# One kernel, one chip: attend moved directly behind the scores, and the PSUM banks dealt out anew

## What was changed

- `attend(G-2)` is done directly behind `scores(G)` in a pair (from pair 1 on); before, `attend(G-1)` stood at the end of the pair.
- The up blocks have bank 4 alone from F = 2 on; `up(F)` waits from F = 3 for `front(F-1)` instead of `front(F-2)`. Bank 5 is used by attend's output (from group 10) and by the turned q and k (from group 12), which therefore wait for low_x(G-2).
- The scores of a group wait for the copies of the probabilities of group G-2; turn_probs no longer waits for copy_qk.
- In a pair on ACT, round_x(G-2) comes behind front(F+3); on DVE, low_x(G-2) comes behind reduces(G).
- Group 9 (the tenth): round_x(9) stands before front(2), low_x(9) between angle(0) and angle(1).

The diff, without the lines of the general path that only rename a bank:

```diff
@@ banks
-        T_BANK, GEN_BANK = 6, 7
+        GEN_BANK, GEN_T_BANK = 7, 6
         def out_bank(G):
-            return 7 if G < AHEAD - 1 else 6
+            return 7 if G < AHEAD - 1 else 5
+
+        def turn_bank(G):
+            return 6 if G <= AHEAD else 5
         def hidden_bank(F):
-            return 2 + F if F < 2 else 4 + F % 2
+            return 2 + F if F < 2 else 4
@@ PE, up
-                if F >= 4:
-                    pe.wait_ge(h_copied, F - 1)
+                if F >= 3:
+                    pe.wait_ge(h_copied, F)
@@ PE, transpose_qk
                 if G > AHEAD:
-                    pe.wait_ge(scores_biased, 4 * (G - 1) + 2)
+                    pe.wait_ge(x_lo_ready, G - 2)
@@ PE, scores
-                if G >= AHEAD:
+                if G == AHEAD:
                     pe.wait_ge(x_lo_ready, G - 1)
+                if G > AHEAD:
+                    for s in probsT_copied:
+                        pe.wait_ge(s, G - 1)
@@ PE, turn_probs
                 if G >= AHEAD - 1:
-                    pe.wait_ge(qkT_copied, min(G + 3, GROUPS))
                     pe.wait_ge(scores_biased, 4 * min(G + 2, GROUPS))
                 if G == GROUPS - 1:
-                    pe.wait_ge(x_lo_ready, G)
+                    for s in probsT_copied:
+                        pe.wait_ge(s, G)
@@ PE, pair
                 if window and G < GROUPS:
                     scores(G)
+                if window and 0 < p and G - 2 < GROUPS:
+                    attend(G - 2)
                 down(F, window)
@@
                 down(F + 1, window)
-                if window and G - 1 < GROUPS:
-                    attend(G - 1)
@@ ACT, pair
-                if window and G - 2 < GROUPS:
-                    round_x(G - 2)
                 if F + 3 < STEPS_ALL:
                     front(F + 3)
+                if window and p > 0 and G - 2 < GROUPS:
+                    round_x(G - 2)
@@ ACT, before pair 0
                 front(1)
+                round_x(AHEAD - 2)
                 front(2)
@@ DVE, pair
-                if window and G - 2 < GROUPS:
-                    low_x(G - 2)
                 if F + 2 < STEPS:
                     angle(F + 2)
                 if window and G < GROUPS:
                     reduces(G)
+                if window and p > 0 and G - 2 < GROUPS:
+                    low_x(G - 2)
@@ DVE, before pair 0
-                for F in range(2):
-                    angle(F)
+                angle(0)
+                low_x(AHEAD - 2)
+                angle(1)
```

More of the change, by code:

```diff
@@ L587, in transpose_qk @@
                 if G > AHEAD:
-                    pe.wait_ge(scores_biased, 4 * (G - 1) + 2)
+                    pe.wait_ge(x_lo_ready, G - 2)
                 for n in range(4):
-                    last = pe.transpose(psum[:, T_BANK, P * n:P * n + P], raw[:, G % 3, n // 2, n % 2], ident[:])
+                    last = pe.transpose(psum[:, turn_bank(G), P * n:P * n + P], raw[:, G % 3, n // 2, n % 2], ident[:])
                 last.then_inc(qk_transposed, 1)
@@ L699, in each @@
                             i, t = divmod(4 * r + n, T)
-                            last = pe.transpose(psum[:, T_BANK, P * n:P * n + P], gen_raw[:, i, t], ident[:])
+                            last = pe.transpose(psum[:, GEN_T_BANK, P * n:P * n + P], gen_raw[:, i, t], ident[:])
                         last.then_inc(gen_transposed, 1)
@@ L752, in copy_qk @@
                 ends = kq[:, j, BACK:Q_AT + 2 * P].rearrange("p (a n) -> p a n", a=2)[:, :, GLOB:]
-                last = act.copy(ends, psum[:, T_BANK].rearrange("p (a n) -> p a n", a=2))
+                last = act.copy(ends, psum[:, turn_bank(G)].rearrange("p (a n) -> p a n", a=2))
                 if r == 0:
                     last = act.copy(kq[:, j].rearrange("p (a n) -> p a n", a=2)[:, :, 0:GLOB],
-                                    psum[:, T_BANK, None, 0:GLOB].to_broadcast((P, 2, GLOB)))
+                                    psum[:, turn_bank(G), None, 0:GLOB].to_broadcast((P, 2, GLOB)))
                 last.then_inc(qkT_copied, 1)
@@ L1099, in each @@
                         dve.wait_ge(gen_transposed, 3 * (PAIRS * b + j) + r + 1)
-                        dve.tensor_copy(gen_qkT[:, 4 * P * r:4 * P * (r + 1)], psum[:, T_BANK]).then_inc(gen_qkT_copied, 1)
+                        dve.tensor_copy(gen_qkT[:, 4 * P * r:4 * P * (r + 1)], psum[:, GEN_T_BANK]).then_inc(gen_qkT_copied, 1)
                 def unit(b, j, h, t, n):
```

## The program it belongs to

```python
scores = scale * q @ k.T + bias          # bias falls with the distance, by a slope per head
keep   = (key < n_global) | (0 <= query - key < n_local)     # 8 and 96 here
a      = softmax(where(keep, scores, -1e9));  attn = a @ v
x      = attn as (3072, 512)
h = x @ w_in;   x = (h * cos(h)) @ w_out                     # layer 1
h = relu(x @ w2_in);  out = (h * h) @ w2_out                 # layer 2
```

## Where the time went without the edit

| | |
|---|---|
| median of three runs | 1276.25 us (1275.69 to 1276.31) |
| profiled execution | 1276.14 us, span 1274.3 us |
| PE busy | 1245.1 us (98% of the span), 6240 instructions |
| PEld busy | 993.8 us (78%) |
| DVE, ACT, POOL busy | 701.5 (55%), 563.7 (44%), 621.1 us (49%) |
| granted clock, mean | 0.993 |
| DMA | 118.80 MB, 93 GB/s |

### One profiled run, no edit

One profiled execution on the slowest core, in us unless ns is written; L12 is line 12 of the kernel. 1 busy time (PEld: TensorE's weight loads), 2 busy tenths in 40 slices (PEclk: granted clock), 3 DMA queues, 4 the chain that ended last, 5 costly groups with the idle time before them and its releaser, 6 DMA issues.

```text
span 1274.3 us, 18119 instructions
## 1 busy us (share of the span) xinstructions
PE 1245.1 (98%) x6240; PEld 993.8 (78%) x6240; DVE 701.5 (55%) x1434; ACT 563.7 (44%) x1164; POOL 621.1 (49%) x687
## 2 busy tenths in 40 slices
PE   5789999999999999999999999999999999999998
PEld 4667777777777777777788888888888888888887
DVE  6568777677777777777788932323233223222222
ACT  4556666666666666666533322222222222222221
POOL 4767555665556656556444433333333333333332
PEclk9889999999999999999999999999999999999999
DMA  4533234333433433342135531131131131311211
GB/s 123 153 96 95 84 111 123 90 98 92 143 94 90 123 102 96 115 123 74 42 124 182 149 135 43 49 116 50 45 113 50 58 105 45 113 53 50 75 50 58
DMA packets 150949, 118.80 MB, mean 93 GB/s; under 512 B 63680, under 2 KB 115008, under 8 KB 150848
## 3 DMA queue, kind: packets, MB, share of 16 engines
q1 hardware_dynamic: 150848, 117.55, 31.0%
HBM read 96.54 MB, written 20.97 MB: 92 GB/s over the span
## 4 chain that ended last, share of the span: by engine, by line
PE 96%; ACT 1%; DVE 1%; DMA 1%; issue 1%; POOL 0%; SPq 0%; ACTq 0%; POOLq 0%
PE psum L554 15%; PE psum L556 14%; PE psum L555 14%; PE psum L573 8%; PE psum L575 7%; PE psum L574 7%; PE psum L580 7%; PE psum L578 7%; PE psum L579 7%; PE psum L609 3%; PE psum L645 3%; PE psum L630 3%; PE psum L590 2%; ACT probs L765 0%; DMA n_words<-in_n_global_dram 0%
## 5 line engine op out<-in xcount | busy, mean ns | idle before, releaser
L470 POOL TENSOR_SCALAR w_out_hi<-w_out_raw 128x512 fp32r<-128x512 f32 x192 | 141.6, 737 | 595.7 <-PE psum L580 320.1
L554 PE MATMUL psum<-x_parts,w_in_hi 128*128 128x512 f32 x768 | 310.4, 404 | 0.0
L556 PE MATMUL psum<-x_parts,w_in_lo 128*128 128x512 f32 x768 | 304.0, 396 | 0.0
L555 PE MATMUL psum<-x_parts,w_in_hi 128*128 128x512 f32 x768 | 303.2, 395 | 0.0
L472 POOL TENSOR_TENSOR w_out_lo<-w_out_raw,w_out_hi 128x512 fp32r<-128x512 f32 x192 | 263.6, 1373 | 16.0
L1010 DVE TENSOR_TENSOR g_lo<-act_a,g_hi 128x512 fp32r<-128x512 f32 x192 | 142.3, 741 | 188.4 <-ACT g_hi L806 185.0
L796 ACT ACTIVATE hs<-psum 128x512 f32<-128x512 f32 x96 | 57.3, 597 | 370.3 <-PE psum L556 370.3
L554 PEld LDWEIGHTS psum<-x_parts,w_in_hi 128*128 128x128 f32 x768 | 144.2, 188 | 36.9 <-issue 6.5
L556 PEld LDWEIGHTS psum<-x_parts,w_in_lo 128*128 128x128 f32 x768 | 144.2, 188 | 34.4
L555 PEld LDWEIGHTS psum<-x_parts,w_in_hi 128*128 128x128 f32 x768 | 144.4, 188 | 31.7
L573 PE MATMUL psum<-g_hi,w_out_hi 128*128 128x512 f32 x384 | 158.5, 413 | 0.0
(11 more groups left out here) (76 smaller groups left out, 1639.1 us busy)
## 6 DMA issues: line engine op xcount, KB each, us to landing
w_out_raw<-in_moe_w_out_dram SPq DMA_DIRECT2D x192, 256.0 KB, 2.7
vals<-in_v_dram SPq DMA_DIRECT2D x80, 112.0 KB
w_stage<-in_moe_w_in_dram SPq DMA_DIRECT2D x32, 256.0 KB, 2.8
w_dram<-w_stage SPq DMA_DIRECT2D x16, 512.0 KB, 3.0
raw<-in_k_dram SPq DMA_DIRECT2D x96, 64.0 KB, 2.4
raw<-in_q_dram SPq DMA_DIRECT2D x96, 64.0 KB, 2.2
y_dram<-y_stage SPq DMA_DIRECT2D x24, 256.0 KB, 3.6
x_raw<-y_dram SPq DMA_DIRECT2D x6, 1024.0 KB, 5.1
```

Of the source, the lines that this page charges most:

```text
L470: pool.tensor_scalar(hi, row, 1.0, 1.0, ALU.mult, ALU.mult).then_inc(w_out_hi_ready, 1)
L554: pe.matmul(to, hi, x[:, 0, c], start=(c == 0), stop=False)
L555: pe.matmul(to, hi, x[:, 1, c], start=False, stop=False)
L556: last = pe.matmul(to, lo, x[:, 0, c], start=False, stop=(c == KC - 1))
```

## Timing with the edit

New time over old: 0.9936, so faster.

The changed kernel takes 1267.24 us (median of four runs, 1267.22 to 1267.93); before, four runs gave 1275.97 us. The ratio is 0.9936, 95% interval 0.9923 to 0.9950: 8.7 us gained (6.4 to 9.8 by the interval), where 10.3 were forecast. 1267.24 us lies inside the forecast range of 1262.5 to 1270.0. The profiled execution has a span of 1265.4 us against 1274.3, 8.9 less.

A forecast was written before the change was run, and what follows sets the result against it. PE was taken to bound the kernel (96% of the chain). From 1276.25 us, 35 further merges at 0.20 (7.0) and the start (3.3) give 10.3 less: 1265.9 us, range 1262.5 to 1270.0.

The forecast's parts named there:

- Edges: Attend behind scores on PE: one narrow-group entry and exit fewer, 0.20 us a pair, 7.2 us over 36 merges.
- Rivals A: Scores-to-attend step exposes a load like a fresh entry: 0.10 us a pair, 1269.5 us, step over 1.1 us; chance 0.10.
- B: Scores' tail is swallowed too: 0.35 us a pair, 1260.7 us, scores to attend under 0.85 us; chance 0.07.
- Start: Start of layer 1: 5.43 us PE wait before scores(11) goes; 4.1 us gained less 0.8 for clock, 3.3.
- The slow case for angle(2): DVE's angle(2) slowed beside POOL's split behind down(0): 1.2 us go, start gain 3.5 instead of 4.7; 4.1 taken.
- Clock: Half clock may return behind the start's remaining PE waits, costing 1.7 us; at even odds 0.8 taken off.
- ACT and the bank: Attention pairs: front(F+4) done t+10.0 after scores start, PE reaches up(F+5) at t+11.7; margin 1.7 us, no cost.
- 1.5 named as a sign: Sign of the forecast: ACT's front(F+4) ends 1.5 us or more before the next up begins.
- Rival D: Single up bank holds PE: ACT 3.2 us later, 0.4 us wait in 36 pairs, 14.4 lost, about 1280; chance 0.05.
- Rival C: Start gives nothing: PE waits for front(4) for all it won, 7.0 us left, 1269.3 us; chance 0.10.
- Rival E: Change does not take hold: edges cost the same wherever attend stands, clock stays low; within 2 us, 1275; chance 0.05.
- SP, POOL, layer 2: Later value loads on SP and POOL's later second split and normalise cost nothing; layer 2 unchanged to 0.5 us.

The follow-up runs named there:

- e3: Changed kernel with attend(G-2) by itself ahead of the pair's first up instead of behind scores; 1274.98 us, ratio 1.0000 to the kernel before.
- e2: Changed kernel with group 9's x (round_x, low_x) back at its old place; 1269.71 us, ratio 0.9953 to the kernel before.
- e4: Kernel before with one bank for the up blocks from F = 2 on, nothing else; 1275.85 us, ratio 1.0000.
- e8: Changed kernel with reduces(11) ahead of angle(2) on DVE in pair 0; 1266.28 us, ratio 0.9924 to the kernel before.
- e9: Changed kernel with POOL's split_out(3) behind normalise(11) in pair 0; 1266.95 us, ratio 0.9931 to the kernel before.
- e5: Changed kernel with attend(G-2) directly ahead of scores(G) instead of behind; 1267.05 us, ratio 0.9934 to the kernel before.
- e6: Changed kernel with four copies to a spare tile on ACT ahead of copy_qk in each pair with attention; 1269.83 us, ratio 0.9955 to the kernel before.
- the two pads: Changed kernel with four or eight spare copies on ACT ahead of copy_qk in each pair with attention; 1269.83 us with four, 1318.23 us with eight.
- e1: Kernel before with group 9's x early (round_x before front(2), low_x between angle(0) and angle(1)), nothing else; 1275.78 us, ratio 1.0002.
- e10: Changed kernel with up(5) alone in bank 5, attend(10) waiting for front(5) in exchange; 1267.02 us, ratio 0.9936 to the kernel before.

## Review

### Why the prediction was right, and where its sum was off

Counted on PE: the gain up to down(2) is 102.78 - 99.90 = 2.9 us, from there to scores(13) 0.1 (with attend(11) set aside, which moved behind them), 34 pairs 5.95, and the rest is even: 8.9. Against the 10.3 of the forecast, the edges gave 1.0 less, the start 0.2 more, and 0.6 was lost ahead of the start.

- **Edges: right in kind, the size a little too large.** 0.20 was forecast, 0.175 measured, 6.0 instead of 7.0 in all. e3 and e2 show that the edges alone carry it. Rivals A (0.10) and B (0.35) fall: scores to attend takes 0.98 us, between the 0.85 and 1.1 named for them. The 0.98 is also what scores took to the first matmul of down before (median of the 34 pairs). The rule that a change of tiling mode drains the engine (the page "TensorEngine Tiling (Array Packing)" of the Trainium skill, section Tiling Modes, Key Properties) agrees: the step between the two groups still has its tail. Where the missing 0.025 lies can be read from the means over the 34 pairs. The second down takes 2.844 us to the next up, where it took 2.925 to attend, and that up 2.888, where it took 2.995 behind attend: 0.188 saved, so 0.19 was right and rounding it to 0.20 was not. The first down and the other up take 0.013 us longer together (2.875 against 2.868, 2.886 against 2.880). Why was not tried.
- **Start: 3.3 forecast, 3.5 found, by other terms.** The changed kernel reaches up(2) 0.6 us later than before (73.55 against 72.97), with the clock down earlier near 58 us; that was not in the sum. From there to down(2) it takes 26.35 us against 29.81, a gain of 3.5. The slow case for angle(2) was the true one (1.3 us, 3.5 in all), where I had taken the middle, 4.1; and the clock stayed up, where I had taken off 0.8. That the two miss by nearly the same amount in opposite directions is luck. And 1.3 of the 3.5 us hang on how long the slow clock lasted in the profiled execution of before, as e4 shows. The waits: 0.77 before up(3), forecast as 0.8; 1.88 before up(5), a little under the 2 to 3 named; and 1.34 before turn_probs(10), where I had put none. Together they are 3.2, the upper end of what I had given for up(5) alone.
- **Clock.** Even odds was a fair reading: behind a wait of 1.9 to 3.0 us before up(5) or attend(10) it fell in e3, e8 and e9 and not in the changed kernel, e5 and e6. The price was about what was named: up(5) and scores(12) cost some 1.5 us in e8 and e9, forecast as 1.7.
- **ACT and the bank: right.** front(F+4) at t+10.35 against t+10.0 forecast, since the table load of the exponentials now stands behind round_x (200.31, 200.70), which I had not counted. Margin 1.4 instead of 1.7, and just under the 1.5 named as a sign. Rival D falls by e4 and the two pads. Its figure was off as well: at a delay of 2.8 us the margin is spent, not the gain, which would take 0.3 us more.
- **Rival C** (the start gives nothing) is wrong for the changed kernel and near the truth for e1: with the turned q and k in bank 6 the medians show no gain, and most of the wait that went comes back as 3.88 us before them. The prediction treated their new wait as free, which was right, and did not say that losing the old one, for reduces(11), is a part of what makes the start pay.
- **Rival E** (the change does not take hold) falls by the 8.7 us and by the pairs.
- **SP, POOL, layer 2: nothing**, as said.

### What to carry to other kernels

Count the places where PE changes the shape of its tiles, and put narrow groups side by side: each time that two narrow groups met, it gave 0.175 us here, without an instruction less. A wait that is taken away pays only if the next one on the same path goes too, and if the clock stays up behind what is left of it: up(5)'s wait alone (e10) brought nothing, as the next wait was as long, and two repairs ahead of it (e8, e9) lost 1.5 us of slow clock behind up(5)'s wait and were even or 0.3 us worse by the trace. All three together brought 3.3 us. Before a difference of 1 us between two executions is given to an edit, both are to be counted from a point ahead of the edit. When a buffer is given up for it, measure the margin by adding idle work to the engine that frees it: the point at which the time begins to rise is the margin.

### What was not expected of the hardware

The same idle time of PE, 1.9 us at the same place, left the clock at 1.00 in two kernels (the changed one and e5) and was followed by some 3 us at 0.50 in two others (e8 and e9). Its length alone does not decide: behind 2.99 us in e3 the clock fell, and behind 2.92 us in e6 it did not:

```profile
96.38 0.47 PE L559 MATMUL psum<-x_parts,w_in_hi 128*128 128x512 f32 x1 [2.92 <-ACT hs L802]
```

```profile
98.00:100.00 2.00, 2.00 (x15) 1.31 (x13) 2.00 (x3) 0.55 (x1) 1.97 (x2) 1.00 0.80 198
```

What decides was not tried. A short wait thus has a price that a single trace does not show. And a DVE step of 0.69 us took 1.67 beside POOL's split of a weight, where the edit of e9 on POOL alone brought it back to 0.69.
